# The 1e-9 added to the softmax row sums in VectorE's accumulating form

## What was changed

The addition of 1e-9 names a second operation and an accumulator output, one column of `row_stats` that nothing reads. Its elementwise result is the same as before.

```diff
             row_sum, row_den, row_inv = (...)
+            den_total = row_stats[:, 7 * QT:7 * QT + 1]
...
             def invert(p, s):
                 dve.wait_ge(exp_done, PT_TILES * p + QT * (s + 1))
-                nc.vector.tensor_scalar(row_den[:, s, :], row_sum[:, s, :], 1e-9, None, ALU.add).then_inc(den_ready, 1)
+                nc.vector.tensor_scalar(row_den[:, s, :], row_sum[:, s, :], 1e-9, None, ALU.add, ALU.add,
+                                        accum_out=den_total).then_inc(den_ready, 1)
                 dve.wait_ge(den_ready, 2 * p + s + 1)
                 wait_from(dve, inv_stored[s], 16 * p)
                 nc.vector.reciprocal(row_inv[:, s, :], row_den[:, s, :]).then_inc(inv_ready, 1)
```

## The computation

```python
B, H, S, D = 2, 8, 768, 64                      # q, k, v; proj is 64 x 6
q_bucket = sum((q @ proj > 0) * 2**arange(6))   # k_bucket likewise
mask = q_bucket[..., :, None] == k_bucket[..., None, :]
scores = where(mask, q @ k.T / sqrt(64), -1e9)
attn = exp(scores - max(scores, -1))
attn = attn / (sum(attn, -1) + 1e-9)
x = (attn @ v)                                  # to 1536 x 512
h = x @ moe_w_in                                # 512 x 2048
g = where(h >= 1, h, where(h <= -1, 0, (h + 1)**2 / 4))
x = g @ moe_w_out                               # 2048 x 512
h = x @ moe2_w_in
out = (h - tanh(h)) @ moe2_w_out
```

## Baseline

| | |
|---|---|
| time, median of 3 runs | 767.65 us (767.25 to 768.83) |
| profiled execution | 767.92 us, span 766.1 us |
| granted TensorE clock | 0.999 |
| busy: TensorE / VectorE / ScalarE / GpSimd | 751.2 / 428.0 / 343.0 / 290.4 us |
| the changed line, 16 executions | 5.5 us busy |
| chain that ended last | TensorE 84%, VectorE 9%, ScalarE 3% |

### Its profile

How to read it: one execution, slowest core, us unless ns; L and a number is a source line. 1 busy time by engine, 2 the same in 40 slices (tenths; PEclk the granted TensorE clock), 3 DMA queues, 4 the chain that set the end, 5 groups by cost and what they waited for, 6 DMA issues and landing times.

```text
span 766.1 us, 11628 instructions
## 1 busy us (share of the span) xinstructions
PE 751.2 (98%) x3712; PEld 635.5 (83%) x3712; DVE 428.0 (56%) x727; ACT 343.0 (45%) x679; POOL 290.4 (38%) x226
## 2 busy tenths in 40 slices
PE   6999999999989999999999999999999999999997
PEld 3889989989978888888888888878888888888886
DVE  6999999999995665344333677762221322232222
ACT  5788888888874333243323433342121321222122
POOL 6677977977969992000000365650000000000000
PEclk9999999999999999999999999999999999999999
DMA  8545445454324241000000123210000100010001
GB/s 272 147 135 141 127 128 138 135 131 127 109 76 133 70 133 61 1 0 1 1 0 1 41 97 104 89 56 1 1 0 1 55 0 0 0 55 1 1 0 56
DMA packets 21320, 50.27 MB, mean 66 GB/s; under 512 B 4814, under 2 KB 6990, under 8 KB 21290
## 3 DMA queue, kind: packets, MB, share of 16 engines
q1 hardware_dynamic: 21146, 49.47, 21.4%
q10 hardware_dynamic: 144, 0.39, 0.1%
HBM read 42.04 MB, written 3.19 MB: 59 GB/s over the span
## 4 chain that ended last, share of the span: by engine, by line
PE 84%; DVE 9%; ACT 3%; issue 2%; DMA 1%; SPq 0%; DVEq 0%; ACTq 0%
PE ps L666 29%; PE ps L585 28%; PE ps L576 8%; PE ps L562 8%; DVE g_raw L899 5%; PE ps L548 4%; PE ps L551 4%; PE ps L504 2%; DMA qk_raw<-qk 1%; DVE g_mid L896 1%; ACT g_hi L776 1%; ACT g_mid L770 1%; DVE p_lo L841 1%; DVE clamped L825 1%; DVE row_stats L832 0%
## 5 line engine op out<-in xcount | busy, mean ns | idle before, releaser
L585 PE MATMUL ps<-x_hi,w 128*128 128x512 f32 (+1 forms) x768 | 251.7, 389 | 0.0
L907 DVE TENSOR_TENSOR g_lo<-g_raw,g_hi 128x512 fp32r<-128x512 f32 x96 | 70.0, 729 | 245.1 <-ACT g_hi L776 245.1
L776 ACT ACTIVATE g_hi<-g_raw 128x512 fp32r<-128x512 f32 x96 | 60.7, 632 | 290.2 <-PE ps L666 228.7
L585 PEld LDWEIGHTS ps<-x_hi,w 128*128 128x128 f32 x768 | 144.1, 188 | 29.5
L585 PE MATMUL ps<-x_lo,w 128*128 128x512 f32 (+1 forms) x384 | 149.4, 389 | 0.0
L666 PE MATMUL ps<-g_hi,w 128*128 128x512 f32 x384 | 125.8, 389 | 0.3 <-DVE g_lo L907 0.3
L666 PE MATMUL ps<-w,g_hi 128*128 128x512 f32 x384 | 118.2, 389 | 0.0
L841 DVE TENSOR_TENSOR p_lo<-ps,p_hi 128x384 fp32r<-128x384 f32 x192 | 97.8, 551 | 12.0 <-ACT p_hi L722 11.4
L366 POOL TENSOR_SCALAR w<-stage 128x1024 fp32r<-128x1024 f32 x32 | 37.7, 1179 | 164.3 <-PE ps L666 163.0
L722 ACT ACTIVATE p_hi<-ps 128x384 fp32r<-128x384 f32 x192 | 84.3, 489 | 31.1 <-PE ps L562 29.7
L712 ACT ACTIVATE probs<-clamped,row_stats 128x768 f32<-128x768 f32 x96 | 89.6, 934 | 7.5 <-DVE clamped L825 7.0
(11 more groups left out here) (58 smaller groups left out, 857.5 us busy)
## 6 DMA issues: line engine op xcount, KB each, us to landing
stage<-weights SPq DMA_DIRECT2D x32, 512.0 KB, 3.3
q_raw<-qq SPq DMA_DIRECT2D x16, 384.0 KB, 4.1
k_raw<-kk SPq DMA_DIRECT2D x16, 384.0 KB, 5.0
qk_raw<-qk SPq DMA_DIRECT2D x15, 384.0 KB, 4.1
v_raw<-v SPq DMA_DIRECT2D x16, 192.0 KB, 4.1
inv_wide<-factors SPq DMA_DIRECT2D x16, 192.0 KB, 4.5
out<-stage SPq DMA_DIRECT2D x12, 256.0 KB, 2.1
q_a<-q_b SPq DMA_DIRECT2D x14, 192.0 KB
```

The source lines that it names most:

```text
L585: last = nc.tensor.matmul(ps[:, f % H_BANKS, :], w[:, f, wp, k * P:(k + 1) * P], xs[:, k, bass.ds(t * TOK, TOK)], start=(k == 0 and wp == ...
L776: nc.scalar.activation(g_hi[:, slot, :], g_raw[:, slot, :], ACT.Copy).then_inc(g_hi_ready, 1)
L907: nc.vector.tensor_tensor(g_lo[:, slot, :], g_raw[:, slot, :], g_hi[:, slot, :].bitcast(F32), ALU.subtract).then_inc(g_split, 1)
```

## A guess before measuring

TensorE was taken to bound the kernel, VectorE the last head pair. Gains of 1.63 + 0.47 + 0.1 = 2.2 us less 0.16 us of reads gave net -2.05: 767.65 - 2.05 = 765.6 us, range 764.8 to 767.4.

## Timing with the edit

The kernel needs nearly the same time, 0.48% less.

| | before | after |
|---|---|---|
| time, median | 768.18 us (767.25 to 769.03, 6 runs) | 763.99 us (763.52 to 765.21, 6 runs) |
| ratio | 1 | 0.9952, 95% interval 0.9942 to 0.9962 |
| profiled execution, span | 767.92 us, 766.1 us | 764.02 us, 762.2 us |
| the addition, longest of 16 | 2.00 us | 0.15 us, and 0.08 us for the accumulator read |
| TensorE waits for line 841 (843 after) | 3.1 us | 1.0 us |

The ratio stands for 3.7 us less (2.9 to 4.5). The prediction was 2.05 us less, with a range down to 764.8 us.

The account below looks back on a forecast made before the run.

Parts of the forecast that it names:

- What bounds the kernel there: Attention: TensorE full from 160 to 207 us; in the last head pair, 207 to 218 us, VectorE sets the pace.
- The addition is blocked by GpSimd: Last head pair: two additions of 2.00 and 0.98 us end with GpSimd subtractions; unblocked, VectorE wins 1.84 and 0.82 us.
- The accumulating form isn't blocked: Last head pair: accumulating addition expected not to block, as line 825's clamp takes 0.94 to 0.96 us beside GpSimd work.
- 1.63 + 0.47 + 0.1 - 0.16 = 2.05 us: TensorE waits behind the two stalls, 1.63 and 0.47 us, plus 0.1 off a later wait, less 0.16 for accumulator reads.
- The price of the accumulator reads: Ahead of the reciprocal: 16 x 0.08 = 1.3 us of VectorE, but only two in the last pair count, 0.16 us.
- the next wait for the clamp: TensorE's 0.88 us wait at 216.40 us: only the 0.1 to 0.2 us by which VectorE gains more comes off.
- From 232 us on TensorE is full and keeps the lead: Behind the attention, from 232 us on, TensorE was said to be full and to set the pace; no gain counted there.
- The range: Whole kernel: 764.8 to 767.4 us around 765.6; chances 0.64 faster by over 0.2%, 0.32 within, 0.04 slower.
- The count of new instructions: VectorE: an accumulator read after each of 16 additions, counted as 1.3 us of busy time, 0.16 us where VectorE leads.

## Afterwards

### Why the prediction named the right cause and too small a gain

The kernel became 3.7 us faster (ratio 0.9952, 0.9942 to 0.9962) for two reasons. The larger one, 2.5 us, is that the plain addition of 128 x 6 numbers waited for GpSimd instructions on SBUF in two places and the accumulating one doesn't. The other, 1.1 us, has nothing to do with the addition: the longer VectorE program moved an 8 KB load of instructions away from the last store.

- **What bounds the kernel there.** The prediction said that VectorE leads in the last head pair and TensorE everywhere else. Right for the attention: with only the last three of 16 additions changed the kernel took 764.62 us (ratio 0.9954), the same gain within the intervals as with all 16.
- **The addition is blocked by GpSimd.** Right. Before, the two long ones ended within 0.04 us of a GpSimd instruction's end. With that GpSimd instruction issued in four quarters and the addition left plain, it took 0.31 us instead of 2.00, and the kernel gained at a ratio of 0.9984. An unused plain addition put ahead of the accumulating one was held for 2.00 us, and the gain at the stalls was gone (30.41 us between the marks around them, 30.35 before and 27.85 after).
- **The accumulating form isn't blocked.** Right: 144 to 151 ns in all 16, one of them in the middle of a 2.40 us GpSimd subtraction. The Trainium skill's page "SBUF — State Buffer", section "Who interferes with whom", says the same: `tensor_scalar` can run in a mode that takes the port pair shared with GpSimd, except in the form that also writes out its accumulator, and then the later of the two blocks fully. The trace agrees with both halves: 2.00 us for the plain form, 0.15 us for the accumulating one, beside the same GpSimd subtraction.
- **The size: 1.63 + 0.47 + 0.1 - 0.16 = 2.05 us.** Too small by about 0.45; measured 2.50 us between two marks around the stalls. The terms were TensorE's idle times as the trace prints them, and these count from the modelled end of a pipelined matmul. Measured from start to start, the two groups of transposes around the first stall stood 3.90 us apart before and 2.12 after, which is 1.78 us; around the second 2.70 (224.46 to 227.16) and 2.06 (222.34 to 224.40), which is 0.64. The kernel before alone would have given nearly the same, as its groups without a stall stand 2.06 us apart (206.59 to 208.65). The price of the accumulator reads is inside these figures; with 0.08 us scattered over the rest of the stretch they make 2.50. The 0.1 us expected off the next wait for the clamp did not come (0.88 us before, 0.89 after).
- **"From 232 us on TensorE is full and keeps the lead".** This is the step that failed outright: it put the gain behind the attention at nothing. It is right up to the last matmul (530.56 and 530.65 us) and says nothing of the 4.88 us behind it, which became 3.75. Before, an instruction load of 8 KB lay beside the last store, nine packets of the store ran on alone from its end, and the span ended 1.1 us later; after, that load lay at 587.1 us, beside matmuls, where it cost nothing that shows. With the first 13 additions changed and the stalls left in place, 1.1 us were gained in the tail alone (766.75 us, ratio 0.9986). With all 16 changed and six covered waits left out, so that VectorE's program had its old 480 instructions, the load and the long tail of 4.91 us were back and the kernel took 765.88 us, ratio 0.9967 (0.9955 to 0.9979; the interval overlaps that of the whole change, and it is the trace that settles it). With the additions plain and three tiny instructions more on VectorE the load and the long tail were gone (3.75 us), though that kernel took 776.62 us because its feed-forward matmuls ran slower. All three traces with 480 instructions (before, GpSimd's subtraction in quarters, waits left out) show the load and a tail of 4.88 to 4.97 us; all five with more show no load and 3.75 to 3.77.
- **The range.** 764.8 to 767.4 us left no room below for anything but the stalls, and 763.99 us came out. The stalls alone, at their measured 2.50 us, would have given about 768.18 - 2.50 = 765.7, inside it; the tail carried the time out. The count of new instructions, 16 executed and 6 in the program, stood in the prediction only as busy time, not as program length.

What stays open: why that length of the program puts a load just there, and why the store is held up by 1.04 to 1.14 us when the load takes 0.31 to 0.64. That the late packets start as the load ends, in all three traces with a long tail, ties them to it; which DMA engine they are on the traces don't hold.

### What to carry to other kernels

Look for one small instruction whose greatest duration is ten times its median, and for another engine's instruction that ends with it: here 2.7 us of VectorE hung on an operation of 0.16 us, and the form of the operation cured it. Size such a gain from start to start of the engine that waits, not by its printed idle time. And look at what happens behind the last matmul in both traces before the whole difference is put down to the change: adding or removing three to six instructions moved 1.1 us here.

### What the runs showed of the hardware

- The reciprocal, like the plain addition an operation of 128 x 6 from SBUF to SBUF on VectorE, was never stretched: 190 to 193 ns in the kernel after, one at 208.73 us in the middle of GpSimd's subtraction.
- The wait goes by the GpSimd instruction that is running, not by its stream: behind the first of four quarters the addition came through after 0.31 us though three more were queued. And what counts is how early the addition starts in it: six plain additions that started in the last 0.2 us of a GpSimd instruction took 0.17 to 0.22 us.
- An instruction load of 8 KB beside the last store cost about 1.1 us, and one at 587.1 us beside matmuls nothing that shows. The Trainium skill's page "Runtime: NRT & Kernel Launch", section "Instruction fetch mechanics", calls the cost of fetching the next block of instructions mostly hidden. At 587.1 us the trace agrees; beside the last store it doesn't.
- With three tiny memsets and a tile of 32 bytes per partition ahead of the weights, 1152 matmuls took 396 instead of 389 ns and the kernel 776.62 us. That so small an edit can cost 1% was not expected, and its cause was not isolated.
